# Fourier stage of a transformer kernel: the channel products split by parity of the output channel

**Profile.** How to read it: one execution, slowest core, us unless ns; L and a number is a source line. 1 busy time by engine, 2 the same in 40 slices (tenths; PEclk the granted TensorE clock), 3 DMA queues, 4 the chain that set the end, 5 groups by cost and what they waited for, 6 DMA issues and landing times.

```text
span 986.7 us, 14726 instructions
## 1 busy us (share of the span) xinstructions
PE 980.9 (99%) x5676; PEld 876.8 (89%) x5677; DVE 420.5 (43%) x1206; ACT 304.4 (31%) x724; POOL 75.0 (8%) x102
## 2 busy tenths in 40 slices
PE   9999999999999999999999999999999999999998
PEld 6787899989989999999999999999999999999997
DVE  5888752222224333536638636635223522221221
ACT  6888641221123222222324422313212311111110
POOL 0011000000000000303303204211000000000000
PEclk9999999999999999999999999999999999999999
DMA  9960032202306511421607604432234412211200
GB/s 263 272 172 13 2 107 80 80 1 80 123 1 203 172 64 34 144 95 50 235 1 229 235 1 130 128 96 96 81 139 135 145 40 96 97 36 61 96 33 32
DMA packets 67222, 101.15 MB, mean 103 GB/s; under 512 B 27185, under 2 KB 34833, under 8 KB 67154
## 3 DMA queue, kind: packets, MB, share of 16 engines
q1 hardware_dynamic: 63666, 90.46, 28.7%
q0 software_dynamic: 3200, 9.45, 3.3%
q10 hardware_dynamic: 288, 0.31, 0.1%
HBM read 67.17 MB, written 33.03 MB: 102 GB/s over the span
## 4 chain that ended last, share of the span: by engine, by line
PE 99%; DVE 0%; issue 0%; DVEq 0%
PE pair_bank L1186 14%; PE pair_bank L1188 14%; PE pair_bank L1187 14%; PE bank L1209 14%; PE bank L1210 14%; PE bank L1208 13%; PE bank L1081 3%; PE pair_bank L1059 3%; PE bank L1254 2%; PE bank L1069 2%; PE bank L1271 1%; PE bank L1107 1%; PE bank L1282 1%; PE bank L1091 1%; PE bank L1294 1%; PE bank L1223 1%
## 5 line engine op out<-in xcount | busy, mean ns | idle before, releaser
L820 DVE SCALAR_TENSOR_TENSOR hl<-pair_bank,hh 128x384 fp32r<-128x384 f32 x192 | 106.9, 557 | 515.5 <-ACT hh L567 515.5
L567 ACT ACTIVATE hh<-pair_bank 128x384 fp32r<-128x384 f32 x192 | 94.4, 491 | 617.2 <-PE pair_bank L1188 617.2
L1186 PE MATMUL pair_bank<-uh,w1h 128*128 128x384 f32 x768 | 260.1, 339 | 0.0
L1188 PE MATMUL pair_bank<-uh,w1l 128*128 128x384 f32 x768 | 259.0, 337 | 0.0
L1187 PE MATMUL pair_bank<-ul,w1h 128*128 128x384 f32 x768 | 258.0, 336 | 0.0
L1210 PE MATMUL bank<-w2h,hl 128*128 128x512 f32 x576 | 227.5, 395 | 0.0
L1209 PE MATMUL bank<-w2l,hh 128*128 128x512 f32 x576 | 227.1, 394 | 0.0
L1208 PE MATMUL bank<-w2h,hh 128*128 128x512 f32 x576 | 226.5, 393 | 0.0
L1186 PEld LDWEIGHTS pair_bank<-uh,w1h 128*128 128x128 f32 x768 | 144.3, 188 | 7.9 <-issue 0.8
L1187 PEld LDWEIGHTS pair_bank<-ul,w1h 128*128 128x128 f32 x768 | 144.3, 188 | 6.9
L1188 PEld LDWEIGHTS pair_bank<-uh,w1l 128*128 128x128 f32 x768 | 144.1, 188 | 0.0
(11 more groups left out here) (108 smaller groups left out, 781.5 us busy)
## 6 DMA issues: line engine op xcount, KB each, us to landing
wraw<-w SPq DMA_DIRECT2D x64, 256.0 KB, 3.6
half<-res SPq DMA_DIRECT2D x36, 256.0 KB, 2.1
res<-half SPq DMA_DIRECT2D x12, 768.0 KB, 6.0
u_in<-un_t SPq DMA_DIRECT2D x12, 768.0 KB, 4.8
u_t<-acts SPq DMA_DIRECT2D x4, 1152.0 KB, 5.0
u_in<-u_t SPq DMA_DIRECT2D x6, 768.0 KB, 5.8
mixed<-res SPq DMA_DIRECT2D x18, 256.0 KB, 2.1
x<-mixed POOLq DMA_DIRECT2D x24, 192.0 KB, 4.9
```

Source lines behind the costliest of these rows:

```text
L567: nc.scalar.activation(hh[:, s % 2, :], hid_bank[s % 2][:, 0:GT], ACT.Relu).then_inc(s_hh, 1)
L820: nc.vector.scalar_tensor_tensor(hl[:, s % 2, :], hid_bank[s % 2][:, 0:GT], 0.0, hh[:, s % 2, :].bitcast(f32), ALU.max, ALU.subtract).then ...
L1186: mm(dst, w1h[:, f, c, :], uh[i][:, c, :], start=(c == 0), stop=False)
L1188: ins = mm(dst, w1l[:, f, c, :], uh[i][:, c, :], start=False, stop=(c == CT - 1))
```

**Starting point.**

| what | value |
|---|---|
| time, median of 3 runs (lowest to highest) | 988.23 us (987.51 to 988.52) |
| the profiled execution's own time | 988.54 us |
| its span in the trace | 986.7 us |
| TensorE matmuls, busy | 980.9 us (99%), 5676 instructions |
| TensorE weight loads, busy | 876.8 us (89%) |
| VectorE, busy | 420.5 us (43%) |
| ScalarE, busy | 304.4 us (31%) |
| GpSimd, busy | 75.0 us (8%) |
| granted TensorE clock, mean | 1.000 |

**Computes.**

```python
X = np.fft.fft(x, axis=1)
X = np.fft.fft(X, axis=2)
mixed = np.real(X).astype(np.float32)
u = x + mixed
mu = np.mean(u, axis=-1, keepdims=True)
var = np.mean((u - mu) ** 2, axis=-1, keepdims=True)
un = (u - mu) / np.sqrt(var + 1e-06)
ch = np.maximum(un @ w_ch1, 0.0) @ w_ch2
return (u + ch).astype(np.float32)
```

**Change tried.** The 257 sums and 257 differences of the channel fold are folded once more. The fold's first step now writes in place over `tmp`; a second step forms 129 + 129 sums and 128 + 128 differences, which meet even and odd output channels separately. The even and odd halves of `even_part` and `odd_part` then lie side by side in one bank, 130 columns each, and each product makes only one of the halves. The number of products is unchanged: per token tile 8 in `even_part` and 6 in `odd_part`, for 3 tiles and 4 batches, 168 in all. The third chunk of the token transform has 2 rows of channels instead of 65. `p_copy` and `combine` put the halves back in order of the channels by writing with a stride of two.

```diff
 VC = DH + 1
 KCOS, KSIN = HALF + 2, HALF
 MC = DM // 2 + 2
-NY = 65
-COS_ROWS = (P, P, NY)
+COS_ROWS = (P, P, 2)
+CHUNK_AT = (0, 258, 128, 386, 130)
+MH = 130
+FOLDED = MC + 2 * P
 SIN_ROWS = (P, P)
 RING = 4
 ARENA_BASE = 16512
...
         dcs = [dft.take(f"dcs{i}", [P, GROUPS, KCOS + KSIN], f32r) for i in range(2)]
         dcc = [dft.take(f"dcc{i}", [P, 5, MC], f32r) for i in range(2)]
         fold = dft.take("fold", [P, 2, 2, MC], f32)
-        eo = [dft.take(f"eo{i}", [P, GROUPS, 2, MC], f32r) for i in range(2)]
+        eo = [dft.take(f"eo{i}", [P, GROUPS, 2 * MC], f32r) for i in range(2)]
         yc = [dft.take(f"yc{i}", [P, 3, KCOS], f32r) for i in range(2)]
         ys = [dft.take(f"ys{i}", [P, 2, KSIN], f32r) for i in range(2)]
         ps_sb = dft.take("ps_sb", [P, 2, MC], f32)
...
         s_sraw, s_shigh, s_slow = sem("s_sraw"), sem("s_shigh"), sem("s_slow")
         s_x2, s_zero = [sem(f"s_x2_{t}") for t in range(GROUPS)], sem("s_zero")
         s_pair0, s_pair = sem("s_pair0"), sem("s_pair")
-        s_fold, s_foldh, s_foldl = sem("s_fold"), sem("s_foldh"), sem("s_foldl")
+        s_ends, s_fold, s_foldh, s_foldl = sem("s_ends"), sem("s_fold"), sem("s_foldh"), sem("s_foldl")
         s_tok, s_yh, s_yl = sem("s_tok"), sem("s_yh"), sem("s_yl")
         s_even, s_odd, s_p = sem("s_even"), sem("s_odd"), sem("s_p")
         s_mid, s_edge, s_ua, s_ub, s_u2 = sem("s_mid"), sem("s_edge"), sem("s_ua"), sem("s_ub"), sem("s_u2")
...
 
         nm = DM // 2 + 1
         CH = 2 * CT
+
+        def by_parity(rows):
+            return rows[:, 0:2 * MH].rearrange("p (h j) -> p h j", h=2)[:, :, 0:MC // 2]
+
+        def interleaved(rows):
+            return rows.rearrange("p (j h) -> p h j", h=2)
 
         def matched(dst, group, c):
 
...
                 if b:
                     act.wait_ge(s_tok, 5 * b)
                 r = TT + 1 if t == 0 else TT
-                nc.scalar.copy(eo[0][0:r, t, :, 0:nm], fold[0:r, t % 2, :, 0:nm]).then_inc(s_foldh, 1)
+                nc.scalar.copy(eo[0][0:r, t, 0:FOLDED], fold[0:r, t % 2, :, :].rearrange("p k c -> p (k c)")[:, 0:FOLDED]).then_inc(s_foldh, 1)
 
             def y_high(b, c):
 
...
                 elif b:
                     act.wait_ge(s_mid, GROUPS * b - t)
                 r = TT + 1 if t == 0 else TT
-                nc.scalar.copy(ps_sb[0:r, t % 2, :], side_bank[(SIDE * b + 5 + 2 * t) % 3][0:r, 0:MC]).then_inc(s_p, 1)
+                nc.scalar.copy(interleaved(ps_sb[0:r, t % 2, :]),
+                               by_parity(side_bank[(SIDE * b + 5 + 2 * t) % 3][0:r, :])).then_inc(s_p, 1)
 
             def root(b):
 
...
                 r = TT + 1 if t == 0 else TT
                 for kind, op in ((0, ALU.add), (1, ALU.subtract)):
                     x = tmp[0:r, sl, kind, :]
-                    nc.vector.tensor_tensor(fold[0:r, sl, kind, 1:nm], x[:, 1:nm], x[:, DM - 1:nm - 2:-1], op)
-                x = tmp[0:r, sl, :, 0:1]
-                nc.vector.tensor_tensor(fold[0:r, sl, :, 0:1], x, x, ALU.max).then_inc(s_fold, 1)
+                    ins = nc.vector.tensor_tensor(x[:, 1:DM // 2], x[:, 1:DM // 2], x[:, DM - 1:DM // 2:-1], op)
+                ins.then_inc(s_ends, 1)
+                dve.wait_ge(s_ends, g + 1)
+                x, flat = tmp[0:r, sl, :, :], fold[0:r, sl, :, :].rearrange("p k c -> p (k c)")
+                sums, differences = flat[:, 0:MC], flat[:, MC:MC + 2 * P]
+                nc.vector.tensor_tensor(sums.rearrange("p (k c) -> p k c", k=2), x[:, :, 0:P + 1],
+                                        x[:, :, DM // 2:P - 1:-1], ALU.add)
+                nc.vector.tensor_tensor(differences.rearrange("p (k c) -> p k c", k=2), x[:, :, 0:P],
+                                        x[:, :, DM // 2:P:-1], ALU.subtract).then_inc(s_fold, 1)
 
             def fold_low(b, t):
 
                 dve.wait_ge(s_foldh, GROUPS * b + t + 1)
                 r = TT + 1 if t == 0 else TT
-                nc.vector.tensor_tensor(eo[1][0:r, t, :, 0:nm], fold[0:r, t % 2, :, 0:nm],
-                                        eo[0][0:r, t, :, 0:nm].bitcast(f32), ALU.subtract).then_inc(s_foldl, 1)
+                nc.vector.tensor_tensor(eo[1][0:r, t, 0:FOLDED], fold[0:r, t % 2, :, :].rearrange("p k c -> p (k c)")[:, 0:FOLDED],
+                                        eo[0][0:r, t, 0:FOLDED].bitcast(f32), ALU.subtract).then_inc(s_foldl, 1)
 
             def y_low(b, c):
 
...
                     dve.wait_ge(s_ub, before)
                 dve.wait_ge(s_p, g + 1)
                 dve.wait_ge(s_odd, g + 1)
-                qb = side_bank[(SIDE * b + 6 + 2 * t) % 3][0:TT, 0:MC]
-                d, s = dif[0:TT, sl, :], tot[0:TT, sl, :]
-                nc.vector.tensor_tensor(d, ps_sb[0:TT, sl, :], qb, ALU.subtract)
-                nc.vector.tensor_tensor(s, ps_sb[0:TT, sl, :], qb, ALU.add).then_inc(s_mid, 1)
+                qb = by_parity(side_bank[(SIDE * b + 6 + 2 * t) % 3][0:TT, :])
+                d, s, ps = dif[0:TT, sl, :], tot[0:TT, sl, :], interleaved(ps_sb[0:TT, sl, :])
+                nc.vector.tensor_tensor(interleaved(d), ps, qb, ALU.subtract)
+                nc.vector.tensor_tensor(interleaved(s), ps, qb, ALU.add).then_inc(s_mid, 1)
                 dve.wait_ge(s_mid, g + 1)
                 x = x2[0:TT, t, :]
                 nc.vector.tensor_tensor(x[:, 0:nm], x[:, 0:nm], d[:, 0:nm], ALU.add)
...
             def along_tokens(b, c):
 
                 if c < 3:
-                    kind, r, c0, ks = 0, COS_ROWS[c], (0, P, 192)[c], slice(0, KCOS)
-                else:
-                    kind, r, c0, ks = 1, P, P * (c - 3), slice(KCOS, KCOS + KSIN)
+                    kind, r, c0, ks = 0, COS_ROWS[c], CHUNK_AT[c], slice(0, KCOS)
+                else:
+                    kind, r, c0, ks = 1, P, CHUNK_AT[c], slice(KCOS, KCOS + KSIN)
                 dst = side_free(b, c)[0:r, 0:ks.stop - ks.start]
                 for t in range(GROUPS):
                     if c == 0:
                         pe.wait_ge(s_foldl, GROUPS * b + t + 1)
                     k = TT + 1 if t == 0 and kind == 0 else TT
                     for i, j in ((0, 0), (0, 1), (1, 0)):
-                        ins = mm(dst, eo[i][0:k, t, kind, c0:c0 + r], dcs[j][0:k, t, ks],
+                        ins = mm(dst, eo[i][0:k, t, c0:c0 + r], dcs[j][0:k, t, ks],
                                  start=(t == 0 and i + j == 0), stop=(t == GROUPS - 1 and i == 1))
                 ins.then_inc(s_tok, 1)
 
...
                 dst = side_free(b, 5 + 2 * t)
                 rows = TT + 1 if t == 0 else TT
                 pk = slice(0, TT + 1) if t == 0 else slice(TT * t + 1, TT * t + 1 + TT)
-                for c in range(3):
+                for c in (0, 2, 1):
 
                     parts = ((0, 0), (0, 1), (1, 0)) if c < 2 else ((0, 0), (1, 0))
-                    k = COS_ROWS[c]
+                    k, odd = COS_ROWS[c], c % 2
                     for i, j in parts:
-                        ins = mm(dst[0:rows, 0:MC], yc[i][0:k, c, pk], dcc[j][0:k, c, :],
-                                 start=(c == 0 and i + j == 0), stop=(c == 2 and i == 1))
+                        ins = mm(dst[0:rows, MH * odd:MH * odd + MH], yc[i][0:k, c, pk], dcc[j][0:k, c, 0:MH],
+                                 start=(c < 2 and i + j == 0), stop=(c > 0 and i == 1))
                 ins.then_inc(s_even, 1)
 
             def odd_part(b, t):
...
                 qk = slice(TT * t, TT * t + TT)
                 for c in range(2):
                     for i, j in ((0, 0), (0, 1), (1, 0)):
-                        ins = mm(dst[0:TT, 0:MC], ys[i][:, c, qk], dcc[j][:, 3 + c, :],
-                                 start=(c == 0 and i + j == 0), stop=(c == 1 and i == 1))
+                        ins = mm(dst[0:TT, MH * c:MH * c + MH], ys[i][:, c, qk], dcc[j][:, 3 + c, 0:MH],
+                                 start=(i + j == 0), stop=(i == 1))
                 ins.then_inc(s_odd, 1)
 
             def un_turned(b, i):
...
         s[:TT, t, KCOS:] = sin[TT * t:TT * t + TT]
     s[TT, 0, :HALF + 1] = -2.0 * (k % 2 == 1)
     c = np.zeros((P, 5, MC))
-    ch, m = np.arange(DM // 2), np.arange(DM // 2 + 1)
-    ang = 2 * np.pi * (np.outer(ch, m) % DM) / DM
-    sinc = np.sin(ang)
-    sinc[:, -1] = 0.0
-    for t in range(2):
-        c[:, t, :DM // 2 + 1] = np.cos(ang)[P * t:P * t + P]
-        c[:, 3 + t, :DM // 2 + 1] = sinc[P * t:P * t + P]
-    c[NY - 1, 2, :DM // 2 + 1] = 0.5 - (m % 2)
+    j, p = np.arange(P + 1), np.arange(P)
+
+    def angles(ch, m):
+        return 2 * np.pi * (np.outer(ch, m) % DM) / DM
+
+    c[:, 0, :P + 1] = np.cos(angles(p, 2 * j))
+    c[:, 1, :P] = np.cos(angles(p, 2 * j[:P] + 1))
+    c[0, 2, :P + 1] = 0.5 - (j % 2)
+    c[:, 3, 1:P] = np.sin(angles(p, 2 * j[1:P]))
+    c[:, 4, :P] = np.sin(angles(p + 1, 2 * j[:P] + 1)) * np.where(p == P - 1, 0.5, 1.0)[:, None]
     return (s.reshape(TT + 1, -1).astype(np.float32), c.reshape(P, -1).astype(np.float32))
 
 
```

**Forecast.** The prediction took TensorE to bound the kernel: 988.2 us, less 5.9 us saved by narrower products, plus 2 us of stalls behind VectorE, gives 984.3 us, with a range of 980.5 to 994.

**After the run.** Run time stayed within half a per cent, up by 0.16%.

The changed kernel takes 989.99 us (median of 22 runs, 988.80 to 990.91) against 988.36 us of the kernel before (22 runs): a ratio of 1.0016, with a 95% interval of 1.0011 to 1.0022. It is slower, by 1.6 us.

The account below looks back on a forecast made before the run.

Parts of the forecast that it names:

- TensorE sets the pace, and what shortens its list shortens the kernel: Whole kernel: TensorE's matmuls are busy for 99% of the span, so a shorter list shortens the kernel unless TensorE must wait.
- So each product saves 35 ns, and 168 of them 5.9 us.: Even and odd parts: each of 168 products falls from 120 ns to 85, saving 5.9 us in all.
- A narrow product costs about 85 ns, since the weight load sets the pace.: Products of 130 columns: attention's 109 ns behind 126 weight columns, scaled to 96, gives 83 ns, taken as 85.
- VectorE's second fold stalls TensorE for about 2 us, 1.4 of them in the first batch.: Token products: added VectorE work delays the last low part, stalling TensorE 1.4 us in the first batch, 2 for all four.
- The rival, narrow products at a quarter of the rate.: 130-column fp32r products take 242 ns each, adding 20 us, kernel about 1010 us; chance given for any slower result: 0.22.

**Why the prediction was wrong.**

Forecast were 984.3 us, 3.9 less than the kernel before; measured were 989.99, 1.6 more than its 988.36. The main cause is one that the forecast didn't have: in each of the 12 even parts two products contract over only 2 rows, and where full-height products and these meet, the weight load no longer overlaps with the product ahead of it. By the trace that cost 3.4 us, and with it the even parts gained nothing from half the columns. Shown by two runs: with 66 rows instead of 2 (64 of them meeting zeros) the changed kernel fell from 990.0 to 986.1 us, and with 2 rows instead of 65 in the kernel before that one rose from 988.2 to 992.3 us. The second cause is a stall behind VectorE that was forecast at 2 us and cost 3.

- **TensorE sets the pace, and what shortens its list shortens the kernel.** Right: in all six traces its matmuls are busy for 99% of the span.
- **The step that failed: "So each product saves 35 ns, and 168 of them 5.9 us."** The narrow products brought 1.7 us. The step took the price of full-height products for all of them. Measured from the first product of a part to the second MLP product behind it, as a mean of 12 parts, an odd part fell from 0.95 to 0.77 us (2.2 us in all), but an even part rose from 1.14 to 1.17 us (0.4 us lost in all). With 66 rows an even part takes 0.89 us. So the short products cost (1.17 - 0.89) x 12 = 3.4 us. In the kernel before, the same two products had 65 rows, 64 of which met zeros in its table too, and cost nothing extra; the change cut them to 2, which looks like less work, and the forecast passed over it.
- **A narrow product costs about 85 ns, since the weight load sets the pace.** Right for products of full height: 83 ns each, with 66 rows in the short ones, where columns alone would give about 60. The forecast scaled this price from attention's products behind 126 columns of weights, which are fp32 and not fp32r, and the step from the one type to the other was not argued. The trace of the kernel before held the price nearer by: attention's products of 65 columns start every 65, 85 and 110 ns (medians) behind 72, 96 and 126 columns of weights. The Trainium skill, "TensorE: Matmul & The Clock Gate", section "LDWEIGHTS (loading the stationary operand)", has the load's time go by the weights' columns and not by the rows of the contraction, at P / 1.2 ns; an estimate from that is 80 ns for 96 columns. The distances agree, 81 to 83 ns a product over a part. The loads' own records agree on the rows alone, 156 ns for 2 rows and 163 for 128; as durations they are twice that estimate.
- **What the next product gives back was left out.** With 66 rows the narrow products start to start save 6.3 us, a little more than forecast, but the load of the 128 columns of weights for the MLP product behind each narrow run starts only 0.06 us ahead of that product, instead of 0.17 or more, and about 50 ns a part are lost there (the product takes 0.44 us and 0.39 behind an odd and an even part, where 0.39 and 0.34 are usual). So even without the 2-row products, the narrow ones would have brought 2.2 + 3.0 = 5.2 us and not 5.9.
- **VectorE's second fold stalls TensorE for about 2 us, 1.4 of them in the first batch.** Right in place, and short in size. The waits are 2.1 us in three batches, the longest 1.43 us. But by the starts the token products lost about 3 us (1.8, 0.6 and 0.6), since behind a wait the weight load starts with its product and not ahead of it. With the third tile's low part made earlier in VectorE's list, the kernel took 987.1 us.
- **The rival, narrow products at a quarter of the rate.** It didn't come: 80 ns an odd product, against the 242 it supposed.

The sum, by these terms: 988.4 - 2.2 + 0.4 + 3 = 989.6 us, against 989.9 for the runs at a mean clock of 1.000. With both causes taken away the kernel took 983.9 us. That this lies close to the 984.3 forecast is in part luck: that kernel has less stall than was forecast, and its products save less.

The trace of the kernel before could have warned of this. The weight loader (PEld) stands idle ahead of loads of 64 rows, and not ahead of those of 65 (behind the bar: busy us, mean ns, then the idle time before them in us and what ended it):

```profile
L1059 PEld LDWEIGHTS pair_bank<-k_loc,q_loc 64*96 64x96 f32 x192 | 11.5, 163 | 8.7 <-issue 6.0 <-DVE low L753 2.2
L1271 PEld LDWEIGHTS bank<-dcc,yc 65*96 65x96 f32 x16 | 2.2, 162 | 0.0
```

L1059 is attention's scores, products of 64 rows that stand between others of 72 to 128. A change between 64 rows and more comes 88 times in that trace, and each time the load starts 0.15 us or more behind the product ahead of it; in 83 of them 0.07 us before that product's recorded end, as it does around the 2-row products. At the 24 changes between 65 and 128 rows it starts 0.003 us behind the product ahead of it or sooner, and so it does in attention where products of 126 rows follow those of 72. So 2 and 64 rows lose the overlap beside full-height neighbours, and 65 and 66 rows keep it. Neighbours of 2 rows keep it between themselves, and so do those of 64: it is the change between the heights that costs, and not the small number of rows by itself. For 64 rows this is read from a trace, and no run varied it.

What stays open is why. The Trainium skill, same page, section "The mechanism" under "Packing small matmuls — row/col tiling", ties the overlap of loads to which strips of 32 rows they use or to a free background buffer. Here loads and products of full height overlap although they use the same rows (83 ns from start to start), and a change of strips alone isn't enough to lose it: 65 rows reach into three strips and 128 into four, and that change keeps the overlap. No run shows what it is in the step from 64 rows to 65 that decides.

**What to carry to other kernels.**

Before products are made narrower, look at what carries the rows: a remainder of a few rows among full-height products can cost more than a padded one, and padding it with rows that meet zeros was free here and worth 3.9 us. When products get narrower, the weight load becomes their price (here from 120 ns at 258 columns to 81 to 83 at 130, behind 96 columns of weights), so count products and weight columns, not only moved columns. When work is added to an engine that seems idle by its share of busy time, look in its list for what TensorE needs next, and put that ahead of what has slack.

**What the runs showed of the hardware that was not expected.**

- Where products with 2 rows of contraction and full-height ones meet, the weight load doesn't overlap with the product ahead of it, on either side of the pair: in the kernel before, with 258 columns, an even part (to the second MLP product behind it) grew from 1.14 to 1.49 us when two of its eight products went from 65 rows to 2. By the trace of the kernel before 64 rows lose the overlap as well, and 65 don't.
- One wait of 1.43 us was followed, in one profiled execution, by a stretch of 3.4 us at a granted clock of 0.51 (the 1.2 GHz level), and in another kernel's execution, with the same wait at the same place, by none. A mean clock of 0.998 stands in 5 of the 33 runs with the wait, and in none of the 42 without it.
